# Transform stage: a ring of six quarter buffers, radix-2 differences in place, routing steps and gate residual placed later in the next batch

### Which function is being tuned?

```python
X = np.fft.fft(x, axis=1)            # 8 x 3072 x 256
X = np.fft.fft(X, axis=2)
x = X.real.reshape(8 * 3072, 256)

# layer 1: gate from normalised rows; layer 2: gate from x @ w_gate
logits = xn @ en.T / tau
expert_idx = np.argmax(logits, axis=1)
gate_w = softmax(logits)[row, expert_idx]
for e in range(8):
    mask = expert_idx == e
    h = np.maximum(x[mask] @ w1[e], 0.0)          # 256 -> 1024
    out[mask] = gate_w[mask, None] * (h @ w2[e])  # 1024 -> 256
```

### Which lines change?

Only the transform stage is touched.

- The ring `yrec` has six quarters in place of five.
- The radix-2 sums go to a smaller `wsum`; the differences are written over their second operand in `xin`. `x_used`, after which SyncE loads the next batch into that `xin`, is signalled after step 16 of the butterflies in place of step 6.
- The subtraction that makes `wg_low` (`gate_residual`) moves out of `combine` to the first point inside butterflies(1) of the next batch. Routing part 1 moves from the first point to the second, behind the radix-2 operations, and part 2 from the second to a new third point, behind `low_part(batch, 4 * h + 1)`.
- TensorE's `ranks` waits for `wg_low_done`, with which it shares a bank.
- On ScalarE five squares (2 to 6), not three, come at the end of a batch, and now ahead of `wg_high`; the remaining six go behind the first three evacuations of the next batch, and the norms behind the third, not the fourth. In half 1 the `high` pieces follow evacuations 0 to 3, not 2 to 5.

```diff
--- before.py
+++ after.py
@@ -23,7 +23,7 @@
 R2 = 0.5 ** 0.5
 WCH = 512
 DEPTH = 4
-RING = 5
+RING = 6
 NORMS = ROWTILES + 1
 NCOL = HALF + 1 + E
 
@@ -229,7 +229,7 @@
 
         with ExitStack() as sa:
             xin = [sb(f"xin{h}", [P, 3 * 8 * P], f32, sa) for h in range(2)]
-            wsum = sb("wsum", [P, 3 * 8 * P], f32, sa)
+            wsum = sb("wsum", [P, 3 * 4 * P], f32, sa)
             tsum = sb("tsum", [P, 12 * P], f32, sa)
             arena = sb("arena", [P, ARENA * P], f32, sa)
             vt = [sb(f"vt{h}", [P, VCOLS + 3], f32, sa) for h in range(2)]
@@ -553,29 +553,28 @@
 
                     x8 = xin[h][:, :]
                     lo, hi = view(x8, 0, [(8 * P, 3), (1, 4 * P)]), view(x8, 4 * P, [(8 * P, 3), (1, 4 * P)])
-                    w8 = wsum[:, :]
-                    add(nc.vector.tensor_tensor(view(w8, 0, [(8 * P, 3), (1, 4 * P)]), lo, hi, ALU.add))
-                    last = nc.vector.tensor_tensor(view(w8, 4 * P, [(8 * P, 3), (1, 4 * P)]), lo, hi, ALU.subtract)
-                    last.then_inc(butterfly, 1)
+                    w4 = wsum[:, :]
+                    add(nc.vector.tensor_tensor(view(w4, 0, [(4 * P, 3), (1, 4 * P)]), lo, hi, ALU.add))
+                    add(nc.vector.tensor_tensor(hi, lo, hi, ALU.subtract))
+                    between(2)
                     dve.wait_ge(butterfly, prior + 6)
-                    dve.sem_inc(x_used[h], 1)
-                    between(2)
                     low_part(batch, 4 * h)
 
                     dve.wait_ge(planes_used[h], batch + 1)
                     ubase = (18 if h == 0 else 24) * P
                     a4 = arena[:, :]
                     add(nc.vector.tensor_tensor(view(tsum[:, :], 0, [(2 * P, 3), (1, 2 * P)]),
-                                                view(w8, 0, [(8 * P, 3), (1, 2 * P)]), view(w8, 2 * P, [(8 * P, 3), (1, 2 * P)]), ALU.add))
+                                                view(w4, 0, [(4 * P, 3), (1, 2 * P)]), view(w4, 2 * P, [(4 * P, 3), (1, 2 * P)]), ALU.add))
                     add(nc.vector.tensor_tensor(view(a4, ubase + 2 * P, [(6 * P, 3), (3 * P, 2), (1, P)]),
-                                                view(w8, 0, [(8 * P, 3), (P, 2), (1, P)]),
-                                                view(w8, 2 * P, [(8 * P, 3), (P, 2), (1, P)]), ALU.subtract))
-                    b_ = [view(w8, (4 + i) * P, [(8 * P, 3), (1, P)]) for i in range(4)]
+                                                view(w4, 0, [(4 * P, 3), (P, 2), (1, P)]),
+                                                view(w4, 2 * P, [(4 * P, 3), (P, 2), (1, P)]), ALU.subtract))
+                    b_ = [view(x8, (4 + i) * P, [(8 * P, 3), (1, P)]) for i in range(4)]
                     f, g = tsum[:, 6 * P:9 * P], tsum[:, 9 * P:12 * P]
                     f, g = (v.rearrange("p (k m) -> p k m", m=P) for v in (f, g))
                     add(nc.vector.tensor_tensor(f, b_[1], b_[3], ALU.subtract))
                     add(nc.vector.tensor_tensor(g, b_[1], b_[3], ALU.add))
                     low_part(batch, 4 * h + 1)
+                    between(3)
                     dve.wait_ge(butterfly, prior + 10)
                     c0, c1 = (view(tsum[:, :], i * P, [(2 * P, 3), (1, P)]) for i in range(2))
                     xb = (12 if h == 0 else 42) * P
@@ -586,6 +585,7 @@
                                                            ALU.mult, ALU.add))
                     low_part(batch, 4 * h + 2)
                     dve.wait_ge(butterfly, prior + 16)
+                    dve.sem_inc(x_used[h], 1)
                     ur = arena[:, (24 if h == 0 else 30) * P:][:, 0:6 * P]
                     ud = arena[:, (30 if h == 0 else 24) * P:][:, 0:6 * P]
                     for n, (part, sign) in enumerate(((0, 1), (0, -1), (3, 1), (3, -1))):
@@ -617,6 +617,8 @@
                     dve.wait_ge(combined, b * CB + CB - 1)
                     nc.vector.tensor_copy(view(yrec[0:1, home(b, SLOTS - 1), :], 0, [(HALF, 2), (1, HALF)]),
                                           view(ab_mid[0:1, :], 0, [(1, 2), (1, HALF)])).then_inc(combined, 1)
+                def gate_residual(b):
+
                     dve.wait_ge(wg_high_done, b + 1)
                     nc.vector.tensor_tensor(wg_low[:], wg_bank, wg_high[:].bitcast(f32), ALU.subtract).then_inc(wg_low_done, 1)
 
@@ -659,7 +661,8 @@
                         settle()
                         step(nc.vector.tensor_scalar_add(rnorm[:], gsum[:], 1e-9))
                         settle()
-                        turn = (-4 * b) % RING % 4 or 2
+                        turn = (-4 * b) % RING
+                        turn = turn if 0 < turn < 4 else 2
                         for lo, hi in ((0, turn * QUARTER), (turn * QUARTER, SLOTS)):
                             at = home(b, lo)
                             step(nc.vector.reciprocal(yrec[:, at:at + hi - lo, GATE], rnorm[:, lo:hi]))
@@ -697,10 +700,12 @@
                     butterflies(0, b + 1, b * (2 * BF) + 2 * BF)
                     combine(b)
                     route(b, 0)
-                    butterflies(1, b + 1, b * (2 * BF) + 3 * BF, lambda n: route(b, n))
+                    behind = {1: lambda: gate_residual(b), 2: lambda: route(b, 1), 3: lambda: route(b, 2)}
+                    butterflies(1, b + 1, b * (2 * BF) + 3 * BF, lambda n: behind[n]())
                 for b in range(B - 1):
                     finish(b)
                 combine(B - 1)
+                gate_residual(B - 1)
                 for part in range(3):
                     route(B - 1, part)
                 dve.wait_ge(slots_built, SLOT_STEPS)
@@ -808,6 +813,7 @@
 
 
                     pe.wait_ge(routing, b * RT + 6)
+                    pe.wait_ge(wg_low_done, b + 1)
                     nc.tensor.matmul(rank, tri_bf[:], onehot[:, :, :].rearrange("p s e -> p (s e)"), start=True, stop=False)
                     for s in range(SLOTS):
                         n = SLOTS - s
@@ -883,7 +889,7 @@
                     nc.scalar.activation(pairs, sumsq[:, 0:NORMS - 2, None].to_broadcast([P, NORMS - 2, 2]), ACT.Sqrt).then_inc(norms_ready, 1)
                     nc.scalar.activation(norm[:, SLOTS - 2:SLOTS], sumsq[:, NORMS - 2:NORMS], ACT.Sqrt).then_inc(norms_ready, 1)
 
-                EARLY = 5
+                EARLY = 7
 
                 def body(b):
                     for h in range(2):
@@ -895,13 +901,14 @@
                         for pair in range(6):
                             act.wait_ge(v_ready, b * 12 + (h * 6 + pair + 1))
                             nc.scalar.activation(vt[h][:, pair * 512:(pair + 1) * 512], vbank[pair % 3][:], ACT.Copy).then_inc(v_evacuated, 1)
-                            if h == 0 and b > 0 and pair < 4:
+                            if h == 0 and b > 0 and pair < 3:
                                 square(b - 1, EARLY + 2 * pair)
                                 square(b - 1, EARLY + 2 * pair + 1)
-                                if pair == 3:
+                                if pair == 2:
                                     norms(b - 1)
-                            if pair >= 2:
-                                high_ahead(b, h, pair - 2, b == B - 1)
+                            ahead = 2 if h == 0 else 0
+                            if ahead <= pair < ahead + 4:
+                                high_ahead(b, h, pair - ahead, b == B - 1)
                             if h == 0 and b > 0 and pair == 5:
                                 gate_exps(b - 1)
                         act.wait_ge(mid_v_ready, b * 2 + h + 1)
@@ -921,11 +928,11 @@
                     if b > 0:
                         act.wait_ge(routing, (b - 1) * RT + 1)
                     nc.scalar.activation(ab_mid[:], midbank[0:1, 0:NCOL], ACT.Copy).then_inc(mid_row_evacuated, 1)
+                    for n in range(2, EARLY):
+                        square(b, n)
                     act.wait_ge(wg_ready, b + 1)
                     act.wait_ge(wg_stored, b * 32 + 32)
                     nc.scalar.activation(wg_high[:], wg_bank, ACT.Copy).then_inc(wg_high_done, 1)
-                    for n in range(2, EARLY):
-                        square(b, n)
 
                 for q in range(4):
                     high_part(0, q)
```

### What does the profiler show before the change?

The page is one execution under the profiler, slowest core; times in us unless marked ns, Lnnn a source line. Parts: engine busy times, 40 slices in busy tenths (PEclk is TensorE's granted clock), DMA queues, the critical chain, the costliest instruction groups (busy, mean ns, idle before and its releaser), DMA issues. The chain is left out here.

```text
span 2888.4 us, 63083 instructions
## 1 busy us (share of the span) xinstructions
PE 2673.9 (93%) x22938; PEld 2421.6 (84%) x22938; DVE 1309.5 (45%) x3916; ACT 1137.7 (39%) x2375; POOL 642.6 (22%) x639
## 2 busy tenths in 40 slices
PE   6867884599999999999999969999999999999998
PEld 5756774599999999999999958999999999999997
DVE  8888884244444544444444433323233333333232
ACT  3444452244444434434444323333333333334332
POOL 2455645111111111111111111111111111111111
PEclk9878886799999999999999989999999999999999
DMA  9567745337354545353635232254341523254220
GB/s 288 162 182 223 236 145 168 102 95 240 100 187 159 182 139 200 101 195 96 213 118 194 63 125 67 72 199 135 110 157 43 203 70 113 71 203 148 85 94 28
DMA packets 250197, 412.56 MB, mean 143 GB/s; under 512 B 41354, under 2 KB 192671, under 8 KB 236704
## 3 DMA queue, kind: packets, MB, share of 16 engines
q1 hardware_dynamic: 221568, 332.60, 36.3%
q0 software_dynamic: 28320, 75.94, 7.5%
HBM read 776.27 MB, written 133.29 MB: 315 GB/s over the span
## 5 line engine op out<-in xcount | busy, mean ns | idle before, releaser
L1161 DVE SCALAR_TENSOR_TENSOR m_hT_low<-m_hbank,m_hT_high 128x512 bf16<-128x512 f32 (+1 forms) x824 | 553.9, 673 | 1387.9 <-ACT m_hT_high L1274 1387.9
L1343 PE MATMUL m_hbank<-m_xT_low,up_high 128*128 128x256 bf16 (+1 forms) x3296 | 755.7, 272 | 0.0
L1345 PE MATMUL m_hbank<-m_xT_top,up_low 128*128 128x256 bf16 (+1 forms) x3296 | 746.0, 270 | 0.0
L1363 PE MATMUL m_ybank<-down_high,m_hT_low 128*128 128x264 bf16 (+1 forms) x3184 | 732.7, 278 | 0.0
L1365 PE MATMUL m_ybank<-down_low,m_hT_high 128*128 128x264 bf16 (+1 forms) x3184 | 728.8, 272 | 0.0
L1274 ACT ACTIVATE m_hT_high<-m_hbank 128x512 fp32r<-128x512 f32 (+1 forms) x824 | 480.5, 583 | 575.8 <-PE m_hbank L1345 575.5
L1340 PE MATMUL m_hbank<-m_xT_high,up_high 128*128 128x256 f32 (+1 forms) x3296 | 589.3, 301 | 6.0 <-DVE m_xT_low L1149 6.0
L1306 ACT ACTIVATE m_yr<-m_ybank,m_meta 128x264 f32<-128x264 f32 (+1 forms) x398 | 169.3, 475 | 779.8 <-PE m_ybank L1365 779.8
L1340 PEld LDWEIGHTS m_hbank<-m_xT_high,up_high 128*128 128x128 f32 x3296 | 443.6, 190 | 17.6 <-DVE m_xT_low L1149 7.2
L1360 PE MATMUL m_ybank<-down_high,m_hT_high 128*128 128x264 f32 (+1 forms) x3184 | 432.5, 288 | 1.0 <-issue 1.0
L1134 POOL DMA_INDIRECT records<-m_yr,m_idx x199 | 193.9, 974 | 1003.0 <-DVE m_idx L1219 915.4
(11 more groups left out here) (195 smaller groups left out, 2162.6 us busy)
## 6 DMA issues: line engine op xcount, KB each, us to landing
up_high<-w_high SPq DMA_DIRECT2D x210, 1024.0 KB, 6.3
down_high<-w_high SPq DMA_DIRECT2D x103, 1056.0 KB
up_low<-w_low SPq DMA_DIRECT2D x210, 512.0 KB, 7.1
down_high<-w_high SPq DMA_DIRECT2D x104, 1024.0 KB, 6.2
down_low<-w_low SPq DMA_DIRECT2D x103, 528.0 KB
down_low<-w_low SPq DMA_DIRECT2D x104, 512.0 KB, 7.3
m_xt<-records SPq DMA_DIRECT2D x192, 258.0 KB, 3.0
m_raw<-in_weights SPq DMA_DIRECT2D x66, 249.0 KB, 3.0
```

Of the source, the lines that this page charges most:

```text
L1161: nc.vector.scalar_tensor_tensor(hT_low[:, j % 2, 2 * i:2 * i + 2, 0:w], hbank[i][:].rearrange("p (c t) -> p c t", c=2)[:, :, 0:w], 0.0, h ...
L1343: nc.tensor.matmul(h, top_half(up_high[:, j % 2, at:at + P]), xT_low[:, c, 0:w], start=False, stop=False, skip_group_check=True)
L1345: done = nc.tensor.matmul(h, up_low[:, j % 2, at:at + P], xT_top[:, c, 0:w], start=False, stop=(c == 1), skip_group_check=True)
L1363: nc.tensor.matmul(y, hT_low[:, j % 2, c, rows], top_half(down_high[:, j % 2, cols]), start=False, stop=False, skip_group_check=True)
```

### What were the times without the change?

| | |
|---|---|
| median of three runs | 2891.16 us (2888.84 to 2894.1) |
| the profiled execution's own time | 2890.57 us |
| its span | 2888.4 us |
| TensorE busy | 2673.9 us (93%) |
| VectorE busy | 1309.5 us (45%) |
| ScalarE busy | 1137.7 us (39%) |
| GpSimd busy | 642.6 us (22%) |
| first expert matmul of layer 1 | at 534.6 us |

### Did it help?

About level: a run takes 0.28% less time than it did.

| | before | changed |
|---|---|---|
| median | 2889.27 us (2886.77 to 2894.77, 17 runs) | 2883.02 us (2876.69 to 2889.65, 17 runs) |
| ratio | 1 | 0.9972, 95% interval 0.9964 to 0.9981 |
| span of the profiled execution | 2888.4 us | 2877.5 us |
| first expert matmul of layer 1 | 534.55 us | 525.36 us |

The kernel became faster by 0.28%, some 8 us, where 21 us were forecast; the time still lies inside the stated range of 2852 to 2885 us. The profiled execution gained 10.9 us, of which 9.2 us were there before the first expert matmul: the expert layers only shifted. So the question is one of the transform stage.

The account below looks back on a forecast made before the run. VectorE was taken to set the pace, busy 48.3 of a batch's 57 us. Of 6.6 us of waits 3.5 are saved, 0.7 given back: net 2.8 to 3 a batch, about 20 in seven, so 2870 us, range 2852 to 2885.

Parts of the forecast that it names:

- VectorE sets the pace of the transform, and its waits for ScalarE come back once a batch: Transform stage: VectorE busy 48.3 of a batch's 57 us; its loss to ScalarE returns for each of seven batches.
- 3.5 us saved a batch, 24.5 in seven: VectorE's waits in the transform: 3.5 of 6.6 us a batch saved, before something is given back.
- 6.6 us of waits a batch, of which 3.1 stay: VectorE's waits for norms (30.2 us), gate's high part (11.8) and scattered quarters (4.4): 46.4 together; 3.1 a batch stay.
- the remaining wait for the norms: VectorE arrives at about 426.8 us, norms come at about 429.2, so 2.4 us of waiting stay.
- The norms, forecast 12.7 us behind the end of the combine: ScalarE's norms after the third evacuation, expected at about 429.2 us instead of 431.15.
- the exponentials: ScalarE's exponentials after evacuation five, at about 434.8 us, some 0.7 us after VectorE reaches its new third point.
- The late input makes raw pieces late, 0.7 us a batch of it reaches the combine: SyncE issues input about 5 us later, ahead of splitting pieces 5 to 7; 0.7 us a batch reaches the combine.
- some 3 us late: Raw pieces ScalarE wants behind evacuations 1 to 3 of half 1 land some 3 us late.
- The wait for scattered quarters, 4.4 us, vanishes: VectorE's wait for scattered quarters, 4.4 us in all, should vanish, as should that for the gate's high part.
- The strongest way to the other side: Late input and raw pieces block ScalarE's half 1 evacuations 5 us a batch: about 2901 us; slower by over 0.2%: 0.06.

### Why was the prediction right in its sign and mechanism, and wrong in size?

The main cause of the outcome: the change's moves and its ring of six quarters take about 34 us away in the transform stage, and the late input load gives 26 us back: the next batch's input is issued some 5 us later than before, ahead of three raw weight pieces that ScalarE now wants earlier. With SyncE splitting the four weight pieces of a half before it issues the next batch's input, and nothing else altered, the changed kernel takes 2856.31 us, a ratio of 0.9882 to the kernel before, where the change as made has 0.9972 (2883.02 us). The difference, 0.009 x 2889 = 26 us, is the late input; what the change gains without it is 0.0118 x 2889 = 34 us. (The intervals of the ratios leave some 5 us either way on the first figure and 4 on the second.) Two other ways to undo the meeting of late input and early want, given below, come within 2.3 us of 2856.31.

- *VectorE sets the pace of the transform, and its waits for ScalarE come back once a batch.* Right. The expert layers only shifted: the first expert matmul moved from 534.55 to 525.36 us, nearly all of the gain, and to 500.64 us with the pieces split first.
- *3.5 us saved a batch, 24.5 in seven.* Right in kind, too small. In the kernel with the pieces split first it is 52.6 us from the end of one combine to the end of the next, mean of seven, before 57.1. The forecast had 6.6 us of waits a batch, of which 3.1 stay. Two sizes were off. The waits were read over 120 to 520 us, which left out those of the first batch, 4.2 us for the norms and 2.5 for the gate. And the remaining wait for the norms, put at 2.4 us in each batch, was 2.6 to 2.8 us in only three batches, 1.1 in three others, and none in the first; TensorE's clock was 0.72 over the 6 us around the first evacuation in a batch with the short wait (338 to 344 us) and 0.52 in one with the long (391 to 397 us); that the clock makes this difference was not tested. The norms, forecast 12.7 us behind the end of the combine, came 11.3 us behind it in the same batch of the change as made (14.7 before), and the exponentials cost 0.4 in place of 0.7 us.
- *The late input makes raw pieces late, 0.7 us a batch of it reaches the combine.* This is the step that failed. The 0.7 us was taken and not worked out from rows. The mechanism was named and stands: ScalarE waited for raw pieces 28.2 us over 120 to 520 us, and not at all before. The size was five times too small: 26 us in seven batches are 3.7 a batch. The loss needs both of the edits that meet there. The late issue and the earlier want together cut the time from issue to want of a piece from 9.8 to 4.6 us, against a median of 6.6 us that a piece takes to land. With the high pieces put back behind evacuations 2 to 5 the kernel took 2857.66 us, with the old buffers, the ring of five among them, and their early input 2861.7 us; with a quarter of the input's bytes, in the same order, 2858.55 us. That the pieces come "some 3 us late" holds for the first of them (2.78 us in the batch read); but two more follow it, each with a wait of its own, and ScalarE stood still for 5.2 us a batch, 36.5 us in all seven.
- *What was missed: the clock.* From the end of the butterflies to the end of the last 512 columns of `vt` the chain grew from 12.3 to 15.2 us a batch, which is ScalarE's waiting. From there to the end of the middle row it grew from 12.6 to 13.7, at unchanged work; with the pieces split first it is 12.4. In six batches, the second to the seventh, TensorE is idle for 2.6 to 4.2 us before the second transform, and in four of these its clock is then 0.50; in the batch read it makes the first three rows 1.83 us apart in place of 0.93. In the other two, with 3.1 and 3.3 us of idle time, the clock stayed at 1.00; why is not shown. With 24 idle matmuls put into that gap the changed kernel took 2874.99 us (ratio 0.9948), though ScalarE waited longer than without them; where there was no gap the same matmuls left the time as it was (0.9881 against 0.9882). By these ratios some 7 us of the 26 are the clock's, by the growth of 1.1 us a batch some 8.
- *The wait for scattered quarters, 4.4 us, vanishes.* Too simple. In the change as made 5.7 us stand for it; with the pieces split first it is gone. With a ring of five and the short batch it is 29.7 us, and the ring of six then gains 9.5 us, part of the 34; in the kernel before, the buffers alone gained nothing (2890.21 us, ratio 0.9999).
- *The strongest way to the other side: raw pieces that block ScalarE by 5 us a batch, 2901 us.* Nearly met. The block was 5.2 us of ScalarE's time and 3.7 us of the whole a batch, the clock's part included, against a saving of 4.9 and not 3.5. That the time stayed inside the range is in part luck: the saving was put 10 us too low and the loss 21 us too low, and the two misses partly cancel.

What stays open is how the 34 us divide among the single moves. With the pieces split first, putting the gate residual back directly behind the combine changed nothing that can be measured (0.9885 against 0.9882): the wait for the gate is then taken out of that for the norms. So the moves' shares do not simply add.

### What carries over to other kernels?

When a buffer is released later, look at what stands behind its load on the same queue and compare, for each such transfer, the time from issue to use with the time from issue to landing in the trace; an urgent small transfer goes ahead of a large one that has 20 us to spare. An evacuating engine that also waits for a DMA passes that wait on to TensorE, and the wait can cost again when TensorE's clock falls in the gap. Waits that one engine has for another, one behind the other, are not to be added up: take them all, as moving squares, norms and exponentials earlier on top of the better order did (2847.43 us, ratio 0.9845), or expect the next one to grow.

### What was unexpected of the hardware?

- Idle times of TensorE between two transforms, with matmuls at 1.00 of the clock ahead of them: behind 3.5 us it was granted 0.50 for the next 6 us; behind 0.6 us in the kernel before it stayed at 1.00. In between the idle time alone does not decide: behind 2.6 us the clock fell, behind 3.1 and 3.3 us, in other batches of the same execution, it did not.
- A raw piece of 256 KB took 6.6 us from issue to landing in the changed kernel and 4.4 us when the input had a quarter of its bytes, medians of all such pieces over 120 to 500 us.
- The five issues of one input load held SyncE's queue for 3.0 to 6.8 us in the changed kernel, and for 2.7 to 4.0 us with a quarter of the bytes and as many rows (loads between 90 and 400 us).
